# When the second half's x and v pieces are loaded among the table loads of a long convolution

**Profiler page.** The page is one execution under the profiler, slowest core; times in us unless marked ns, Lnnn a source line. Parts: engine busy times, 40 slices in busy tenths (PEclk is TensorE's granted clock), DMA queues, the critical chain, the costliest instruction groups (busy, mean ns, idle before and its releaser), DMA issues.

```text
span 1403.2 us, 22600 instructions
## 1 busy us (share of the span) xinstructions
PE 1396.5 (100%) x8342; PEld 1384.6 (99%) x8342; DVE 851.5 (61%) x1100; ACT 1000.6 (71%) x1428; POOL 189.0 (13%) x157
## 2 busy tenths in 40 slices
PE   9999999999999999999999999999999999999999
PEld 9999999999999999999999999999999999999998
DVE  5745546746666666666666666666666666666664
ACT  6654355556777777777777777777777777777775
POOL 5579206430000000000000000000000000000000
PEclk9999999999999999999999999999999999999999
DMA  8643414560000000000000000000000000000000
GB/s 245 154 123 112 147 56 127 171 178 1 19 19 19 18 18 18 18 18 10 11 16 18 18 18 18 18 18 18 18 18 18 18 18 18 18 18 18 6 7 13
DMA packets 32645, 63.74 MB, mean 45 GB/s; under 512 B 3964, under 2 KB 24876, under 8 KB 32348
## 3 DMA queue, kind: packets, MB, share of 16 engines
q1 hardware_dynamic: 32064, 62.76, 15.5%
q10 hardware_dynamic: 540, 0.42, 0.1%
HBM read 50.38 MB, written 6.39 MB: 40 GB/s over the span
## 4 chain that ended last, share of the span: by engine, by line
PE 97%; ACT 1%; POOL 1%; DVE 0%; DMA 0%; issue 0%; ACTq 0%
PE ps L1204 26%; PE ps L1206 26%; PE ps L1205 26%; PE ps L884 5%; PE ps L450 4%; PE ps L900 4%; PE ps L947 3%; PE ps L953 3%; PE ps L925 1%; ACT big L646 1%; POOL big L401 0%; DMA big<-in_net 0%; PE ps L865 0%; PE ps L872 0%; POOL big L594 0%
## 5 line engine op out<-in xcount | busy, mean ns | idle before, releaser
L1192 DVE TENSOR_TENSOR act_lo<-act_f,act_hi 128x832 fp32r<-128x832 f32 x480 | 487.0, 1025 | 120.9 <-ACT act_hi L1148 112.6
L1204 PE MATMUL ps<-act_hi,w_hi 128*128 128x416 f32 x960 | 338.4, 353 | 0.7 <-DVE act_lo L1192 0.7
L1204 PE MATMUL ps<-in_hi,w_hi 128*128 128x416 f32 x960 | 336.6, 351 | 0.0
L1205 PE MATMUL ps<-act_lo,w_hi 128*128 128x416 f32 x960 | 336.2, 350 | 0.0
L1206 PE MATMUL ps<-act_hi,w_lo 128*128 128x416 f32 x960 | 336.0, 350 | 0.0
L1206 PE MATMUL ps<-in_hi,w_lo 128*128 128x416 f32 x960 | 335.6, 350 | 0.0
L1205 PE MATMUL ps<-in_lo,w_hi 128*128 128x416 f32 x960 | 334.9, 349 | 0.0
L1190 DVE CAST act_hi<-act_f 128x832 fp32r<-128x832 f32 x240 | 142.6, 594 | 292.0 <-ACT act_f L1143 292.0
L1138 ACT ACTIVATE relu<-ps 128x832 f32<-128x832 f32 x240 | 207.8, 866 | 130.6 <-PE ps L1206 126.5
L1145 ACT ACTIVATE act_f<-ps 128x832 f32<-128x832 f32 x240 | 207.2, 863 | 102.0 <-PE ps L1206 101.9
L1143 ACT ACTIVATE act_f<-relu 128x832 f32<-128x832 f32 x240 | 216.1, 901 | 22.1 <-ACT relu L1138 0.4
(11 more groups left out here) (74 smaller groups left out, 1063.9 us busy)
## 6 DMA issues: line engine op xcount, KB each, us to landing
f_ring<-in_fwd SPq DMA_DIRECT2D x52, 240.0 KB, 2.6
big<-in_inv SPq DMA_DIRECT2D x27, 338.0 KB
big<-in_x_by_channel SPq DMA_DIRECT2D x16, 390.0 KB
big<-in_v_by_channel SPq DMA_DIRECT2D x16, 390.0 KB
x_tile<-in_x_by_tile SPq DMA_DIRECT2D x30, 208.0 KB, 2.7
xy_tile<-big SPq DMA_DIRECT2D x60, 104.0 KB, 2.5
out<-yT SPq DMA_DIRECT2D x30, 208.0 KB, 1.9
big<-in_pos_by_pair SPq DMA_DIRECT2D x15, 208.0 KB, 5.0
```

What stands on the lines that cost most here:

```text
L1192: nc.vector.tensor_tensor(lo[:, :, :], f[:, :, :], hi[:, :, :].bitcast(F32), ALU.subtract)\
L1204: nc.tensor.matmul(to, w_hi[w][:, cols], hi, start=first, stop=False)
L1205: nc.tensor.matmul(to, w_hi[w][:, cols], lo, start=False, stop=False)
```

**Old kernel.**

| what | before |
|---|---|
| time, median of 3 runs | 1404.78 us (1404.5 to 1405.3) |
| profiled execution, its own time | 1405.3 us |
| its span | 1403.2 us |
| TensorE busy | 1396.5 us (100% of the span) |
| VectorE / ScalarE / GpSimd busy | 851.5 / 1000.6 / 189.0 us |
| all waits of TensorE up to 420 us | 1.2 + 1.1 + 0.3 + 0.3 + 0.2 us |
| step 2 of half 0 | about 66 to 136 us of the span |
| one table load, 240 KB, issue to landing | 2.6 us (median) |

**Reference program.**

```python
def _attn_ref(x, v, pos_emb, w1, w2):
    h_filt = (np.maximum(pos_emb @ w1, 0.0) @ w2) * np.exp(-0.01 * np.arange(S))[:, None]
    u = x * v
    Uf = np.fft.rfft(u, n=2 * S, axis=1)
    Hf = np.fft.rfft(h_filt, n=2 * S, axis=0)
    y = np.fft.irfft(Uf * Hf[None, :, :], n=2 * S, axis=1)[:, :S, :]
    return (x * y).astype(np.float32)
# then h = x @ w_in; x = (relu(h) ** 2) @ w_out
# then h = x @ w_in2; out = (h * sigmoid(1.702 * h)) @ w_out2
```

**Change tried.** In half 0's step 2, GpSimd begins the pieces of half 1 at group 3 instead of group 5, so that every multiply and fold of pieces 0 to 4 stands two groups earlier. Piece 0 of x and v is loaded in one go at the end of step 1, ahead of all table loads from group 4 on; before, its halves stood behind the table loads of groups 5 and 6. Piece 5 is loaded ahead of the table load of group 22 (its wait, for the fold of piece 3, stands there too); before, it stood behind the last table load. Piece 6 keeps its place.

```diff
-U_FIRST = 5
-FIRST_U_AT = 5, 6
+U_FIRST = 3
...
-        def load_u(h, i, both=(0, 1)):
+        def load_u(h, i):
 
             c = h * HC + i * PC
-            for n in both:
-                sp.dma_start(x_and_v(h, i)[n], (x_ch, v_ch)[n][:, c:c + PC, :]).then_inc(ld_u[i], 16)
+            for to, rows in zip(x_and_v(h, i), (x_ch, v_ch)):
+                sp.dma_start(to, rows[:, c:c + PC, :]).then_inc(ld_u[i], 16)
...
         stage_done(sp, "s1", 0)
+        load_u(1, 0)
         for k in range(RING, NG):
+            if k == NG - RING:
+                sp.wait_ge(u_folded, PIECES + 3 + 1)
+                load_u(1, 5)
             load_f(0, k)
-            if k in FIRST_U_AT:
-                load_u(1, 0, (FIRST_U_AT.index(k),))
-        for i, consumed in ((5, 3), (6, 4)):
-            sp.wait_ge(u_folded, PIECES + consumed + 1)
-            load_u(1, i)
+        sp.wait_ge(u_folded, PIECES + 4 + 1)
+        load_u(1, 6)
```

**Predicted.** TensorE was taken to bound step 2 of half 0, busy without a gap. 1404.8 plus waits of 2.8 and 3.0 made 1410.6, taken as 1410.2 us for somewhat better overlap, range 1406.8 to 1413.0.

**Effect.** The edit cost 0.58% of the run time.

| what | before | after |
|---|---|---|
| time, median of 9 runs each | 1405.12 us | 1412.74 us |
| ratio after to before, 95% interval | | 1.0058 (1.0039 to 1.0077) |
| profiled execution, its own time; its span | 1405.3; 1403.2 us | 1411.62; 1409.5 us |
| TensorE busy | 1396.5 us | 1397.7 us |
| mean granted clock of TensorE | 1.000 | 0.999; 0.995 to 0.999 over the timed runs but the one of 2842 us |

The change makes the kernel slower by 0.6%; 1405.12 times the ratio is 1413.3 us. The runs after lie between 1411.1 and 1419.1 us, where eight of the nine before lie between 1404.5 and 1405.4 and the ninth took 1411.5. One of the nine executions after took 2842 us, twice the time; it is left out of the ratio, no trace of it exists, and it stays unexplained.

What follows compares the result with a forecast made beforehand.

Steps and rivals of the forecast that it cites:

- Two waits for tables: Half 0's step 2: 0.8 MB of x and v ahead of table loads makes TensorE wait 2.8 us and about 3 us.
- Both SyncE's wait and the bytes make the wait at group 22: Piece 5 (about 4 us), then table 22, issue after the fold at 119.5; landing near 125.2, wanted at 122.24 us.
- the strongest way to the other side: Queue serves table loads beside x and v pieces, both land in time; only GpSimd's 0.3 us counts: 1404.5 us.
- The sum of waits alone: Whole kernel: 1404.8 + 2.8 + 3.0 = 1410.6 us, taken as 1410.2 for transfers that overlap somewhat better.
- The size of the first wait: Table group 4: slack 1.1 us, piece 0 ahead takes 4.0 us at 200 GB/s, so TensorE waits about 2.8 us.
- So nothing comes back: Before step 3: GpSimd's last addition could come 0.3 us earlier, but VectorE's part ends at 136.7 us, so no gain.

**Why the prediction was right about the waits and wrong about their price.**

**Two waits for tables: right.** The prediction said that each of the two x and v pieces, 0.8 MB put ahead of a table load, makes TensorE wait, about 2.8 us at group 4 and 3 us at group 22. In the profiled execution of the changed kernel they were 1.69 and 3.53 us, 5.2 of the 7.0 us that it lost between the start of step 2 and step 3. Each alone makes the kernel slower: with only piece 0 early it took 1410.2 us, with only piece 5 early 1410.7, and with both back in place and GpSimd's work still early 1404.4, no different from before. These two waits are the main cause of the loss.

**Both SyncE's wait and the bytes make the wait at group 22: right as reckoned.** The prediction let piece 5 and then table 22 go out only when GpSimd's fold of piece 3 ends, at 119.5 us; its landing time of 125.2 us holds 1.7 us for the table behind piece 5 that it does not name. In the profiled execution the fold held the table back by 2.4 us, the issue of piece 5 by 0.8, and behind piece 5 it took 5.5 us to land instead of 2.6; 2.6 us of slack take off from that. With piece 0 in its old place, SyncE's wait for the fold kept and piece 5 put right behind table 22 instead of ahead of it, the table landed in 2.7 us, just in time, and the kernel took 1406.8 instead of 1410.7 us. A wait of 1.5 us came at group 23 instead, whose table landed 5.9 us after its issue. So the delay falls on the table issued behind the piece, which also disposes of the strongest way to the other side (tables served beside the pieces, 1404.5 us). The Trainium skill, "DMA: Bandwidth & Descriptors", section on queues, rings and completion order, says that on each DMA engine the descriptors of a ring are consumed in ring order; by that rule a small load behind a large one waits for it, and these two landings agree.

**The sum of waits alone: this is the step that failed.** "Sum: 1404.8 + 2.8 + 3.0 = 1410.6" priced a wait at its own length and put what follows it at nothing, without a reason. The measured time is 1412.7 us by the median and 1413.3 by the ratio, which is at and just above the top of the range, 1413.0. The waits themselves were not short: 5.2 us in the profiled execution, against the 5.8 forecast. The missing term is the clock behind them. When TensorE had been idle for 3.5 us the granted clock fell from 1.00 to 0.50 for about 3.4 us, and sixteen matmuls took 1.76 us longer; another 0.4 us went in restarting after the two waits. The Trainium skill, "TensorE: Matmul & The Clock Gate", section on HAM oscillation, tells of such a case, where each wait for a DMA is followed by matmuls at the low clock, and puts the loss at half of the throttled time; by that rule the 3.4 us here give an estimate of 1.7 us, and the trace agrees with 1.76. The trace before has no wait above 1.2 us, and the clock reads 1.00 around that one (before step 3), which says nothing about waits of 3 us. With 3.5 us of useless matmuls put into TensorE's second wait in the changed kernel, the clock stayed at 1.00 there and the eight matmuls behind it took 1.15 us instead of 2.06; in time it did not show (1413.3 us), and in the traced run the first wait had grown to 3.2 us with half clock behind it. With the same matmuls put into the first wait, and only piece 0 early, the mean clock was 1.00 in all ten runs, and the median 1408.2 us instead of 1410.2. The profiled execution, at 1411.6 us, is below the median of 1412.7; what the others lost beyond it was not traced.

**The size of the first wait: right on average, in part by luck.** In the four profiled executions with piece 0 early, TensorE was ready for table 4 before it landed by 1.2, 1.7, 3.2 and 5.4 us (in the last case useless matmuls filled 3.5 of it); their mean is near the 2.8 us forecast, but no single one is. Two things go with it. The loads of pieces 1 to 4, which stand ahead, were issued from 56.0, 54.4, 54.9 and 57.2 us on, and the queue moved 230, 214, 208 and 210 GB/s in the window from 62 to 66 us: the shortest wait has the fastest queue and the longest the latest start. No run set either by itself, so that this is read from four traces and not shown. With piece 0 in its old place TensorE did not wait at group 4, neither with a start at 56.0 us and 238 GB/s nor with one at 54.7 and 208. The changed kernel passes such differences on to TensorE, and where the clock falls behind the wait, they grow: with only piece 0 early, the run at mean clock 1.000 took 1406.6 us and those at 0.997 took 1411.0 and 1412.1. That fits the runs of 1415 to 1419 us of the whole change, whose clocks are 0.998, 0.996 and 0.995, but no trace was taken of those, so their make-up stays argued.

**"So nothing comes back": wrong, by 0.35 us.** The prediction said that step 3 would not gain from GpSimd's last addition coming earlier, because VectorE's own addition for the last group ended at 136.7 us anyway. TensorE's wait before step 3 fell from 1.16 to 0.81 us. VectorE's addition was not independent: it took 0.80 us before, where it overlapped GpSimd's addition, and 0.45 us after, and in both it ended about 0.1 us after GpSimd's. In time it is too small to tell: with only GpSimd's work early the kernel took 1404.4 us, a ratio of 0.9997 (0.9987 to 1.0007).

**What to carry to other kernels.**

A load's cost on a shared queue is paid by the next load behind it, so before moving bytes forward compare them with the slack (landing to first use) of every small load that they will now stand ahead of; here 0.8 MB or about 4 us against 1.1 us. A wait of the issuing engine ahead of a small load takes from the same slack (2.4 us of 2.6 here). Then price a TensorE wait of some 3 us above its own length, since the matmuls behind it may run at half clock: in the traces here that was 1.8 to 2.6 us more. When the slack is gone, expect the run-to-run differences of the transfers to appear in the time as well, and judge the kernel by several runs rather than by one profile.

**What the runs showed of the hardware that was not expected.**

The granted clock stayed at 1.00 after waits of 1.19, 1.54 and 1.69 us, and fell to 0.50 around those of 3.22, 3.53 and 3.91 us. In the kernel with only piece 5 early it fell while TensorE still stood idle, until 125.35 us, and came back in the window from 130 to 131 us:

```profile
123.00:124.00 1.00, 0.00 (x0) 0.00 (x0) 0.39 (x1) 0.00 (x0) 1.00 (x1) 0.82 0.99 219
124.00:125.00 1.00, 0.00 (x0) 0.00 (x0) 0.00 (x0) 0.00 (x0) 1.00 (x2) 0.50 1.01 305
```

Of these 6.8 us at half clock TensorE was idle for 1.7, and the loss was 2.6 us, about half of the rest; after the 3.22 and 3.53 us waits the half clock lasted 3.4 us and cost 1.8.

The same loads, pieces 1 to 4 of x and v, moved at 208 to 238 GB/s in the window from 62 to 66 us of the eight profiled executions.

An addition of VectorE over 120 x 64 elements took 0.80 us where it began 0.71 us before the end of an addition of GpSimd's (135.88 to 136.59), and 0.45 us where it began 0.36 us before such an end (135.44 to 135.80, GpSimd's work alone early). The second of them, in the timeline of the kernel with only GpSimd's work early (start us, us):

```profile
135.44 0.45 DVE L824 TENSOR_TENSOR big<-big 120x64 f32<-120x64 f32 x1
```

Both end 0.09 us after GpSimd's. The six other traces, all with GpSimd's work early, have it at 0.44 to 0.45 us too, begun 0.36 to 0.37 us before the end of GpSimd's. The Trainium skill, "GPSIMD Engine Reference", section on specifications, says that GpSimd shares its SBUF interfaces with VectorE and contends with VectorE instructions that have two SBUF inputs, as this addition has. By that rule VectorE's addition would stretch while GpSimd's runs, and the rows agree so far. They do not show that it stretches only then, since GpSimd went straight on to its next operations, and no run took it apart.
